# Early expert products in ten pieces beside the rounds of a delta-rule attention

### What is the reference?

```python
# attention: 4 x 8 heads, 768 steps, head size 48
k_n = k / (norm(k) + 1e-6)
for t in range(768):
    y[t] = q[t] @ state
    state += beta[t] * outer(k_n[t], v[t] - k_n[t] @ state)
x = y as (3072, 384)
# mixture of 8 experts, 384 -> 1024 -> 384, dense
P = exp(x @ w_gate - max); 8 times: rows then columns normalised
out = sum over e of P[:, e] * (relu(x @ w1[e]) @ w2[e])
# feed-forward 384 -> 2048 -> 384
h = out @ w_in
result = (h * sigmoid(1.702 h)) @ w_out
```

### What does the change do?

The six early units of a round become one stream of 54 products, cut at products 1, 5, 11, 18, 23, 28, 33, 43 and 45; a piece can end within a unit or hold parts of two. The units and the other users of the two banks take them in turns. The turning of the attention's output (`turned`) and the logits have places of their own. The order of the level products, chain steps and Gram products on TensorE changes, and so do the orders of the round on VectorE, ScalarE and GpSimd; on GpSimd `scaled` becomes two steps, `scaled_keys` at the start of a round and `scaled_values` at its end, with a semaphore each, and the norm steps are placed one by one. The fillers are issued at eight places as before. Lines that only take up the new names, the new semaphore in the loads and the new order of the store queue are left out.

```diff
@@ -74,29 +74,38 @@
     return alone + both + later
+UP_AT = (0, 1, 2, 3, 4, 7)
+TURN_AT, LOGIT_AT = 5, 6
+
+
 def slots(p):
     items = [None] * 8
     if EARLY_FROM <= p < 24:
-        for k, at in enumerate((0, 1, 2, 3, 5, 7)):
+        for k, at in enumerate(UP_AT):
             items[at] = ("up", UPS * (p - EARLY_FROM) + k)
     if 1 <= p <= 18:
-        items[4] = ("turn", p - 1)
+        items[TURN_AT] = ("turn", p - 1)
     if p % 3 == 1 and 4 <= p <= 19:
-        items[6] = ("logit", (p - 4) // 3)
+        items[LOGIT_AT] = ("logit", (p - 4) // 3)
     if p % 3 == 2 and 5 <= p <= 20:
-        items[6] = ("flip", (p - 5) // 3)
+        items[LOGIT_AT] = ("flip", (p - 5) // 3)
     return items
-def slot_before(p, at):
-
-    n = 8 * p + at - 2
-    while n >= 0:
-        if (item := slots(n // 8)[n % 8]) is not None:
-            return item
-        n -= 2
-    return None
+USERS = [item for p in range(25) for item in slots(p) if item is not None]
+FIRST_UP = USERS.index(("up", 0))
+
+
+def bank_of(item):
+
+    return 4 + max(USERS.index(item) - FIRST_UP + 1, 0) % 2
+
+
+def user_before(item):
+
+    users = [other for other in USERS[:USERS.index(item)] if bank_of(other) == bank_of(item)]
+    return users[-1] if users else None
 def build(nc, kq_rows, kv_cols, beta_cols, w_gate, w1, w2, w_in, w_out, masks, out):
...
@@ -522,25 +537,39 @@
                     def body(p):
                         ser, dbl, pre = pair(p), pair(p + 1), pair(p + 2)
-                        def early(at, parts=range(9)):
-
-                            if (item := slots(p)[at]) is None:
-                                if -1 <= p < EARLY_FROM and at < 4:
+                        def bank_free(item):
+
+                            if (last := user_before(item)) is not None:
+                                done = {"up": act_e, "turn": dve_t, "logit": dve_lt, "flip": act_logit}[last[0]]
+                                pe.wait_ge(done, last[1] + 1)
+
+                        def early(first, end):
+
+                            if not EARLY_FROM <= p < PAIRS:
+                                if -1 <= p < EARLY_FROM and first < 4 * PRODUCTS:
                                     for _ in range(BUSY):
                                         pe.matmul(bank[:, BE + 1, 3 * P:4 * P], ident16[:, :], ident16[:, :],
                                                   start=True, stop=True)
                                 return
-                            if 0 in parts and (last := slot_before(p, at)) is not None:
-                                done = {"up": act_e, "turn": dve_t, "logit": dve_lt, "flip": act_logit}[last[0]]
-                                pe.wait_ge(done, last[1] + 1)
-                            if item[0] == "up":
-                                early_products(pe, item[1], BE + at % 2, parts)
-                            elif item[0] == "turn":
-                                turn_early(item[1], BE + at % 2)
-                            elif item[0] == "logit":
-                                logit_products(item[1], BE + at % 2)
-                            else:
-                                logit_flip(item[1], BE + at % 2)
+                            for k in range(first // PRODUCTS, -(-end // PRODUCTS)):
+                                item = slots(p)[UP_AT[k]]
+                                parts = range(max(first - k * PRODUCTS, 0), min(end - k * PRODUCTS, PRODUCTS))
+                                if 0 in parts:
+                                    bank_free(item)
+                                early_products(pe, item[1], bank_of(item), parts)
+
+                        def turned():
+
+                            if (item := slots(p)[TURN_AT]) is not None:
+                                bank_free(item)
+                                turn_early(item[1], bank_of(item))
+
+                        def logits():
+
+                            if (item := slots(p)[LOGIT_AT]) is not None:
+                                bank_free(item)
+                                what = logit_products if item[0] == "logit" else logit_flip
+                                what(item[1], bank_of(item))
                         def level(what, lev, *streams):
                             for a in streams:
@@ -555,48 +584,54 @@
                             if ser is not None:
                                 what(ser, a)
-                        head, rest = range(0, 3), range(3, 9)
-                        level(level_y, 1, 0, 1)
-                        early(0, head)
+                        early(0, 1)
+                        level(level_y, 1, 0)
+                        level(level_y, 1, 1)
+                        early(1, 5)
                         chain(key_state, 0)
-                        level(level_x, 1, 0, 1)
+                        level(level_x, 1, 0)
+                        level(level_x, 1, 1)
                         gram(0)
-                        early(0, rest)
-                        level(level_y, 2, 0, 1)
+                        early(5, 11)
+                        level(level_y, 2, 0)
+                        level(level_y, 2, 1)
+                        chain(key_state, 1)
+                        early(11, 18)
+                        level(level_x, 2, 0)
                         chain(solve, 0)
-                        chain(key_state, 1)
-                        level(level_x, 2, 0)
-                        early(1, head)
                         level(level_x, 2, 1)
-                        early(1, rest)
-                        level(level_y, 3, 0, 1)
+                        early(18, 23)
+                        level(level_y, 3, 0)
+                        level(level_y, 3, 1)
+                        early(23, 28)
+                        level(level_x, 3, 0)
+                        level(level_x, 3, 1)
                         chain(solve, 1)
-                        early(2, head)
-                        level(level_x, 3, 0, 1)
                         chain(product, 0)
                         level(level_y, 4, 0)
-                        early(2, rest)
                         level(level_y, 4, 1)
                         gram(1)
+                        early(28, 33)
+                        level(level_x, 4, 0)
+                        level(level_x, 4, 1)
                         chain(product, 1)
-                        level(level_x, 4, 0, 1)
-                        early(3, head)
+                        level(level_y, 5, 0)
+                        early(33, 43)
+                        level(level_x, 5, 0)
                         chain(correct, 0)
-                        level(level_y, 5, 0)
-                        early(3, rest)
                         level(level_y, 5, 1)
+                        early(43, 45)
                         chain(correct, 1)
-                        level(level_x, 5, 0)
-                        early(4)
+                        level(level_y, 6, 0)
                         level(level_x, 5, 1)
-                        early(5)
+                        turned()
                         chain(outputs, 0)
-                        level(level_y, 6, 0, 1)
-                        early(7, head)
-                        early(6)
-                        level(level_x, 6, 0, 1)
+                        level(level_x, 6, 0)
+                        level(level_y, 6, 1)
+                        logits()
                         chain(outputs, 1)
-                        early(7, rest)
+                        level(level_x, 6, 1)
+                        early(45, 54)
                     pe.wait_ge(ld_const, 48)
...
@@ -667,33 +706,33 @@
                             if ser is not None:
                                 what(ser, a)
+                        levels(1, 0)
+                        levels(1, 1)
                         if late is not None:
                             attended(late, 1)
-                        levels(1, 0)
-                        levels(1, 1)
+                        early(0)
                         levels(2, 0)
-                        early(0)
                         levels(2, 1)
+                        early(1)
                         chain(solved, 0)
+                        levels(3, 0)
+                        levels(3, 1)
                         chain(solved, 1)
                         if nrm is not None:
                             roots(nrm)
-                        early(1)
-                        levels(3, 0)
-                        levels(3, 1)
+                        levels(4, 0)
                         early(2)
-                        levels(4, 0)
                         levels(4, 1)
                         early(3)
-                        early(4)
-                        early(5)
                         levels(5, 0)
                         levels(5, 1)
-                        early(6)
+                        early(4)
+                        turn()
```

(131 more changed lines are left out.)

27 lines of the change are left out of this document (12 added, 15 removed).

### What did one profiled run look like?

One profiled execution on the slowest core, in us unless ns is written; L12 is line 12 of the kernel. 1 busy time (PEld: TensorE's weight loads), 2 busy tenths in 40 slices (PEclk: granted clock), 3 DMA queues, 4 the chain that ended last, 5 costly groups with the idle time before them and its releaser, 6 DMA issues.

```text
span 2450.3 us, 41885 instructions
## 1 busy us (share of the span) xinstructions
PE 2401.2 (98%) x17603; PEld 2329.4 (95%) x17603; DVE 1005.2 (41%) x2165; ACT 659.3 (27%) x1445; POOL 823.8 (34%) x831
## 2 busy tenths in 40 slices
PE   5999999999899999999999999999999999999999
PEld 4888888888899999999999999999999999999999
DVE  4866666664533333333333333333333343333332
ACT  3444444444321112111111111111111123222222
POOL 4655454542331333312302311321230413453432
PEclk9999999999999999999999999999999999999999
DMA  2233333322311111101110110110111100000001
GB/s 98 73 119 111 112 110 116 108 90 95 116 65 46 33 52 65 52 2 51 52 39 14 52 39 14 52 52 3 50 52 39 52 27 14 14 27 1 1 20 59
DMA packets 83963, 134.01 MB, mean 55 GB/s; under 512 B 5568, under 2 KB 62144, under 8 KB 83776
## 3 DMA queue, kind: packets, MB, share of 16 engines
q1 hardware_dynamic: 83776, 131.33, 16.2%
HBM read 98.28 MB, written 33.03 MB: 54 GB/s over the span
## 4 chain that ended last, share of the span: by engine, by line
PE 74%; DVE 1%; issue 0%; ACT 0%
PE bank L1321 41%; PE bank L1292 32%; PE bank L200 1%; PE bank L1268 0%; DVE rowsum L1513 0%; PE bank L1328 0%; PE bank L1219 0%; DVE route L1529 0%; PE bank L1211 0%; DVE route L1517 0%; DVE rowsum L1511 0%; ACT h_out L210 0%; DVE rowsum L1515 0%; DVE colsum L1521 0%; PE bank L1228 0%
## 5 line engine op out<-in xcount | busy, mean ns | idle before, releaser
L1321 PE MATMUL bank<-w_hl,h_hl 128*128 128x384 f32 x5760 | 1018.2, 334 | 0.0
L1321 PEld LDWEIGHTS bank<-w_hl,h_hl 128*128 128x128 f32 x5760 | 1000.2, 188 | 0.0
L1292 PE MATMUL bank<-x_early,w_hl 128*128 128x384 f32 x3024 | 539.1, 334 | 0.7 <-ACT h_out L210 0.7
L1292 PEld LDWEIGHTS bank<-x_early,w_hl 128*128 128x128 f32 x3024 | 525.1, 188 | 1.0 <-issue 1.0
L1173 POOL TENSOR_TENSOR h_hl<-h_raw,h_hl 128x384 fp32r<-128x384 f32 x144 | 141.8, 1015 | 951.7 <-ACT h_hl L1391 951.7
L1399 ACT ACTIVATE h_hl<-bank 128x384 fp32r<-128x384 f32 x368 | 181.1, 492 | 907.4 <-PE bank L1292 907.4
L1464 DVE SCALAR_TENSOR_TENSOR h_hl<-bank,h_hl 128x384 fp32r<-128x384 f32 x368 | 205.0, 557 | 412.2 <-ACT h_hl L1399 412.2
L1486 DVE SCALAR_TENSOR_TENSOR x_sum<-bank,route,x_sum 128x384 f32<-128x384 f32 x288 | 177.9, 618 | 391.0 <-PE bank L1321 391.0
L200 PE MATMUL bank<-x_early,w_hl 128*128 128x384 f32 x1296 | 287.2, 354 | 0.4 <-ACT h_out L210 0.4
L1292 PE MATMUL bank<-x_late,w_hl 128*128 128x384 f32 x1440 | 256.6, 334 | 0.0
L1292 PEld LDWEIGHTS bank<-x_late,w_hl 128*128 128x128 f32 x1440 | 250.1, 188 | 0.0
(11 more groups left out here) (125 smaller groups left out, 1914.3 us busy)
## 6 DMA issues: line engine op xcount, KB each, us to landing
w_raw<-in_moe_w SPq DMA_DIRECT2D x52, 768.0 KB, 6.3
h_early<-h_out SPq DMA_DIRECT2D x144, 192.0 KB, 1.9
h_raw<-h_early SPq DMA_DIRECT2D x36, 768.0 KB, 4.5
kq_t<-in_kq_rows SPq DMA_DIRECT2D x48, 256.0 KB, 2.7
kv<-in_kv_cols SPq DMA_DIRECT2D x24, 384.0 KB, 3.5
out<-x_sum SPq DMA_DIRECT2D x6, 576.0 KB, 3.0
w_raw<-in_moe_w_in SPq DMA_DIRECT2D x4, 768.0 KB, 4.3
w_raw<-in_moe_w_out SPq DMA_DIRECT2D x4, 768.0 KB, 4.4
```

The lines of the kernel that those rows point to most:

```text
L1292: m = pe.matmul(bank[:, f, 0:TB], w1_hl[hn % 2][:, a, kc, f * P:(f + 1) * P], x_at(c, kc, b * TB, TB), start=n + kc == 0, stop=n == len(PA ...
L1321: m = pe.matmul(bank[:, 4 + t, 0:DM], h_hl[:, s % 2, a, f, t * P:(t + 1) * P], w2_hl[hn % 2][:, c, f, :], start=n + f == 0, stop=n == len( ...
```

### How fast was the old version?

| | before |
|---|---|
| median of three runs | 2451.62 us |
| the profiled execution | 2452.09 us, span 2450.3 us |
| TensorE busy over the span | 2401.2 us (98%) |
| TensorE busy, 60 to 100 us | 38.16 of 40 us |
| VectorE busy, 60 to 100 us | 36.23 of 40 us |
| TensorE busy, 400 to 500 us | 98.79 of 100 us |
| VectorE, ScalarE, GpSimd, 400 to 500 us | 67.33, 46.53, 49.22 us |
| one masked copy of a level (VectorE) | 0.417 us |
| one cast of a level (ScalarE) | 0.59 us |
| granted clock of TensorE, 60 us to the end of the attention | 1.00 |

### Faster or slower?

Faster: a run takes 0.83% less time than it did.

The changed kernel takes 2431.68 us (median, 2431.32 to 2431.84) against 2451.37 us beside it: ratio 0.9917, 95% interval 0.9903 to 0.9931, or 19.7 us less.

A forecast was written before the change was run, and what follows sets the result against it. TensorE was taken to set the pace in rounds with early products; 2451.6 - 3.6 (entries) - 3.0 (waits) + 1.5 (first rounds) = 2446.5, taken as 2446 us, range 2440 to 2453.

The forecast's parts named there:

- two entries fewer in a round: TensorE's early pieces: nine entries from 16-bit work instead of eleven, about 0.09 us each over 20 rounds, saving 3.6 us.
- the one for waits: TensorE's waits inside rounds for ScalarE's copy of a level, 4.9 us in 19 waits: about 3 us would go.
- the one for the first rounds: Rounds ahead of early products: less work between halves of levels 3 and 5 costs 0.2 to 0.4 us each, 1.5 us.
- f32 products that touch: On TensorE, one f32 product formerly behind a piece now stands apart, the turning moves beside the outputs; counted as even.
- The risk that was named: Levels 4 to 6: VectorE's work between levels opens 0.5 us waits every round, about 2457 us; slower by over 0.2%: 0.13.

### Why the forecast had the direction and missed the size

The forecast was 2446 us, from three terms: 3.6 us for two entries fewer in a round, 3.0 us for waits, and 1.5 us lost ahead of the early products. The measured 2431.68 us is 14 us lower. Two of the three terms failed: the one for waits was half of what it should have been, and the one for the first rounds had the wrong sign. They account for 8 of the 14 us; the direction was right although one of its three reasons was not.

The main cause of the measured 19.7 us is waits of TensorE that the new schedule of the four engines takes away, not the fewer cuts: moving two casts of ScalarE ahead, in the kernel before and with nothing else changed, brings 6.3 us, and the new orders in the rounds without early products bring 3.5 us, against 3.6 us for the entries. What the terms measured:

| term | forecast | measured | by |
|---|---|---|---|
| two entries fewer, 20 rounds | -3.6 us | -3.6 us | 2 x 20 x 0.089 us |
| level waits for ScalarE's casts | -3.0 us | -6.3 us | two casts moved in the old kernel |
| rounds without early products | +1.5 us | -3.5 us | old orders there alone |
| f32 products that touch | 0 | about -1 us | one group 0.50 to 0.44 us, once a round |
| not assigned by a run | 0 | about -5 us | difference to 19.7 us |

The second and third row share up to 0.6 us: with the two casts alone moved, the first early product already starts 0.6 us sooner.

**The entries were right.** The forecast had 0.09 us each time f32 work follows 16-bit work, and two such entries fewer in a round. Five 16-bit products put inside pieces cost 0.089 us each more than the same five at the pieces' ends, counted in the twelve middle rounds; and in the same rounds of the changed kernel the early products take 123.7 us of the queue where they took 125.9 us, 2.2 us for 24 entries. Their recorded busy time fell by 9.1 us (287.2 to 278.1 us in all), but that counts the overlap at the end of each piece and is no measure of the queue. TensorE's weight loads are recorded at 186 to 192 ns for f32 and 97 to 100 ns for f16, a difference about as large as the entry; no run shows that it makes it. The Trainium skill, "TensorE: Matmul & The Clock Gate", section "Weight-path perf modes — Fast Weight Load (FWL) and DoubleRow", says that weights of 128 columns load at about twice the speed unless the type is f32. The trace agrees in the two durations; the page gives no cost for changing between the two.

**The wait term was mis-sized by half, and put down to the wrong thing.** The forecast took 3 of the 4.9 us that the table of waits showed, because the outputs would now lie between the halves of level 6. ScalarE's order was enough to cause them: both casts of level 5 stood behind a ReLU before which ScalarE sat idle for 1.40 us, until a unit of nine products was done. Moving just these two casts ahead in the old kernel, with TensorE's order untouched, took it from 2452.03 to 2445.70 us. The term came out at twice the size since the table of waits lists less than the gaps cost: in the round looked at it names 0.31 and 0.20 us where the starts of the groups show 0.48 and 0.36 us. The 0.16 to 0.17 us between them is what a group's record runs on past its place in the queue (four products are recorded as 0.28 us and take 0.12 us from start to start), so a gap shorter than that shows as no wait at all, and TensorE reads as busy in it. In 8 of 12 middle rounds the two halves of level 6, which should start 0.12 us apart, started 0.44 to 0.49 us apart. The Trainium skill, "TensorE: Matmul & The Clock Gate", section "Architectural detail: the array is 16× 32×32, not 1× 128×128", says that ScalarE's and VectorE's queues are strictly first in, first out; the trace agrees with its 1.40 us in front of two casts whose products were done.

**The charge for the first rounds had the wrong sign.** The forecast looked at the shorter distances between halves of levels 3 and 5 and charged 1.5 us. Those did cost: TensorE's waits for the masked copies rose from 0.6 to 2.8 us at one place, and fell from 2.0 to 1.1 us at the other. But it left out the largest wait of that stretch that an order can change, 8.1 us for VectorE's transposes, which the new orders cut to 4.5 us. With the old orders in those rounds alone, the changed kernel took 2435.20 us, 3.5 us more; with the new orders there alone, the changed program took 2452.69 us, 4.3 us less than with all orders old. GpSimd's part in it is the scaling of keys and values, no longer in one place between the steps that the transposes need: with GpSimd's old order alone put back the kernel took 2434.37 us, and the wait for the transposes was 7.3 us.

**Touching f32 products were not quite even.** The forecast counted them as nothing. Four f32 products (state times keys) behind an early piece take 0.41 to 0.42 us in place of 0.50 us, and 0.44 us where only a piece follows them. An early piece behind an f32 product gains nothing (1.16 us for six products either way). Parting four such touches in a round cost 2 us beyond the work added.

**The risk that was named did not come.** VectorE's squares, subtraction and Gram steps between levels opened no wait in the middle rounds: TensorE is busy for 100.00 of 100 us between 400 and 500 us, and between the fifth and the seventeenth turning its only listed wait for VectorE is one of 0.2 us. It would have come with orders that do not fit each other: the old VectorE order beside the new others took 2473.94 us, and the old TensorE order beside the new others 2528.34 us.

**What stays open** is about 5 us. The traces say where: of the 8.1 us gained in the twelve middle rounds about 2.3 are in none of the terms, and of the about 7.2 us gained from there to the end of the attention about 3.6. One us of the latter is two waits of TensorE (0.64 us for VectorE's right side, 0.37 us for a ReLU) that are gone. The rest is short gaps behind the level and chain products, less the 1.2 us lost again behind the attention; no run parts it from the joint effect of four orders. The other edits of the program are no gain by themselves: with all four old orders it took 2456.98 us, 5 us over the kernel before.

### What carries over to other kernels?

When one engine is 98% busy, look for its gaps by start-to-start times of equal groups, since the record of a pipelined group covers short ones, and then in the queue of the engine that should have released them: an operation that waits for a long unit holds back every short one behind it, and moving the short one ahead costs two lines. Orders on several engines are one schedule: change them together and time them together, since half of a good change can be worse than none (2470 and 2572 us here with one engine's new order, from 2457 us with none). Rounds at the start that lack the filling work of the others need a reckoning of their own, which begins with the largest wait in them. And a control must match in every stage: here a helper that was called more often also issued more fillers, 3 us that looked like part of the effect.

### What did the runs show of the hardware that was not expected?

- Many waits of about 1 us also go with a lower granted clock: 0.93 between 200 and 300 us with TensorE's old order, at 90% busy, and 1.00 in the kernel before at 99.6%. So that kernel seems to have lost more than its waits, up to 38 us of 97 by the estimate from its mean clock (0.983 against 0.998); the clock was not tested by itself.
- Taking away 9 us of filler products in the first rounds made the kernel 6.6 us slower in the median and scattered its times over 14.7 us. The times follow the clock: 0.996 over the span in the executions of 2430 to 2434 us, 0.990 to 0.991 in those of 2442 to 2445 us.
- A single 16-bit product of 64 columns takes 0.04 us in the queue, but 0.13 us with the entry that it makes the f32 products behind it pay again.
